# A recurrent attention with two expert layers on one Trainium2 core: the first pair of heads prepared head by head, its phase sums ahead of its decay rows, its inputs through two queues, and spare products in its stage

**Profiler page.** The page is one execution under the profiler, slowest core; times in us unless marked ns, Lnnn a source line. Parts: engine busy times, 40 slices in busy tenths (PEclk is TensorE's granted clock), DMA queues, the critical chain, the costliest instruction groups (busy, mean ns, idle before and its releaser), DMA issues.

```text
span 1347.7 us, 28894 instructions
## 1 busy us (share of the span) xinstructions
PE 1249.4 (93%) x12130; PEld 1089.7 (81%) x12130; DVE 703.8 (52%) x1011; ACT 661.0 (49%) x1227; POOL 178.7 (13%) x164
## 2 busy tenths in 40 slices
PE   2799999999999998999999999999998699999996
PEld 2688888888888887788888888888886599999996
DVE  3699999999999989411211111111123344444442
ACT  7688888888888866112222222212222244444442
POOL 1000000000000000111232332313234111111111
PEclk9799999999999999999999999999999799999998
DMA  5115555566555426400010010000002233334333
GB/s 116 37 37 160 162 153 154 150 172 185 175 171 149 140 66 230 141 0 24 0 47 1 12 36 1 24 1 18 6 4 79 59 131 132 137 136 133 132 138 114
DMA packets 198641, 126.83 MB, mean 94 GB/s; under 512 B 159340, under 2 KB 178579, under 8 KB 198528
## 3 DMA queue, kind: packets, MB, share of 16 engines
q1 hardware_dynamic: 194176, 115.72, 29.0%
q0 software_dynamic: 4352, 9.47, 1.9%
HBM read 73.04 MB, written 53.70 MB: 94 GB/s over the span
## 4 chain that ended last, share of the span: by engine, by line
PE 57%; DMA 1%; issue 1%; POOL 1%; ACT 0%; POOLq 0%; DVE 0%; ACTq 0%
PE m_x L1383 11%; PE m_a L1372 11%; PE m_b L1372 11%; PE e_h L1479 10%; PE e_y L1491 10%; PE m_tr L1404 1%; PE e_tr L1465 1%; DMA xe<-xs_scratch 1%; PE m_tr L1397 1%; PE m_tr L1390 0%; POOL xs_scratch L1179 0%; PE m_a L1404 0%; DMA xs_scratch<-x2s,pos 0%; POOL pl L1190 0%; POOL out L1210 0%
## 5 line engine op out<-in xcount | busy, mean ns | idle before, releaser
L1287 DVE TENSOR_TENSOR pr<-asb,m_b 128x512 f32<-128x512 f32 x72 | 49.6, 688 | 352.2 <-ACT asb L1106 352.2
L1106 ACT COPY asb<-m_a 128x512 f32<-128x512 f32 x72 | 42.3, 587 | 356.9 <-PE m_b L1372 356.9
L777 PE MATMUL score<-QK 96*64 96x32 f32 x5376 | 184.6, 225 | 15.1 <-DVE QK L583 6.6
L777 PEld LDWEIGHTS score<-QK 96*64 96x64 f32 x5376 | 172.7, 140 | 29.4 <-DVE QK L583 11.0
L583 DVE TENSOR_TENSOR QK<-QK,E 96x1536 f32<-96x1536 f32 x80 | 140.5, 1756 | 4.8 <-PE score L777 4.8
L1190 POOL TENSOR_TENSOR pl<-pr,ph 128x512 fp32r<-128x512 f32 x72 | 92.7, 1287 | 346.6 <-ACT ph L1112 346.6
L735 PE MATMUL turn<-msk,arena 128*96 128x128 f32 x576 | 90.1, 295 | 45.7 <-ACT arena L347 29.9
L1479 PE MATMUL e_h<-xeh,early 128*128 128x512 f32 x384 | 121.3, 394 | 1.6 <-DVE xel L1331 1.6
L1342 DVE SCALAR_TENSOR_TENSOR hl<-e_h,hh 128x512 fp32r<-128x512 f32 x64 | 44.3, 692 | 149.6 <-ACT hh L1146 149.6
L735 PEld LDWEIGHTS turn<-msk,arena 128*96 128x96 f32 x576 | 60.9, 132 | 62.9 <-issue 20.4
L1383 PE MATMUL m_x<-ph,WH 128*128 128x512 f32 x216 | 90.4, 419 | 0.7 <-POOL pl L1190 0.6
(11 more groups left out here) (224 smaller groups left out, 2830.9 us busy)
## 6 DMA issues: line engine op xcount, KB each, us to landing
xs_scratch<-zeros SPq DMA_DIRECT2D x12, 3072.0 KB, 11.3
raw<-w SPq DMA_DIRECT2D x19, 1536.0 KB, 6.9
xe<-xs_scratch SPq DMA_DIRECT2D x9, 768.0 KB, 6.4
arena<-a_re SPq DMA_DIRECT2D x32, 144.0 KB, 2.8
arena<-a_im SPq DMA_DIRECT2D x32, 144.0 KB, 3.0
arena<-k SPq DMA_DIRECT2D x32, 144.0 KB, 2.8
arena<-q SPq DMA_DIRECT2D x32, 144.0 KB, 3.1
vB<-v SPq DMA_DIRECT2D x64, 72.0 KB, 2.7
```

The source lines that it names most:

```text
L777: last = pe.matmul(score[n % 2][CH * g:CH * g + CH, a * HALF:(a + 1) * HALF], KT[i][0:R2, h, c * CH:(c + 1) * CH], x, start=True, stop=True)
L1106: act.copy(asb[:, n % 2, :], ap_[n % 2][:, 0:TW]).then_inc(s["a_out"], 1)
L1287: dve.tensor_tensor(pr[:, n % 2, :], asb[:, n % 2, :], bp_[n % 2][:, 0:TW], ALU.mult).then_inc(s["prod_done"], 1)
```

**Starting point.**

- median of 3 executions: 1349.62 us (1347.78 to 1354.68)
- the profiled execution: 1349.49 us
- its span (first to last instruction): 1347.7 us
- TensorE busy over the span: 93%
- VectorE, ScalarE busy over the span: 52%, 49%

**Task.**

```python
mag = sqrt(a_re**2 + a_im**2)
scale = minimum(mag, 0.999) / (mag + 1e-06)
a_re_n, a_im_n = a_re * scale, a_im * scale
for t in range(S):
    S_re, S_im = ar * S_re - ai * S_im + outer(k[t], v[t]), ar * S_im + ai * S_re
    y[t] = q[t] @ S_re
x = (a * b) @ w_out            # a = x @ w_a, b = x @ w_b, over 3072 tokens
# then 8 experts, one per token: gate * relu(x @ w1[e]) @ w2[e]
```

**Modification.** It touches only the attention. What it does:

- The loads of re and im of unit 0 are issued head by head, re by SP (semaphores `re_in`, `a_in0`) and im by ScalarE (`im_in`, `a_in0`), the latter ahead of ScalarE's first table load. On SP the masks and matrices come next, then k and q of unit 0, then `load_a(1)`, then k and q of unit 1.
- Stages -2 and -1 are no longer taken from the loop (`for t in STAGES[2:]`); each engine's work in them is written out. The helpers take a head `h`, and work on its 288 columns; head 0 signals semaphores of its own (`..._0`).
- The sign of unit 0 is made by VectorE in two operations with constants (`first_sides`), between `sums` and `magnitude`.
- The phase sums of unit 0 come ahead of its decay rows, in `fill_order` and on TensorE. The four copies of decay rows are VectorE's (`first_rows_out`), between half rotations.
- ScalarE's signs of unit 1 and squares of unit 2 come behind the rows of q of unit 0; VectorE's `sums(2)` goes from the end of stage -1 into stage 0, behind `decay(1)`.
- Spare products: 22 ahead of unit 0's phase sums; in stage 0 seven behind `scores(0, 1)`, six behind `scores(0, 2)`, ten behind `scores(0, 4)`. The single spares among the rows of stage -1 are gone.

```diff
+            if t == -1:
+                fill_order += [("phase", 0, f) for f in both]
+                fill_order += [("r", 0, f) for f in range(4)]
...
-            load_a(0)
-            load_a(1)
+            sp.dma_start(by_chunk(raw["re"][0][:, :])[:, 0], a_re[0, 0].rearrange("(c p) d -> p c d", p=P)).then_inc(s["re_in"], 16)
+            sp.dma_start(by_chunk(raw["re"][0][:, :])[:, 1], a_re[0, 1].rearrange("(c p) d -> p c d", p=P)).then_inc(s["a_in0"], 16)
             sp.dma_start(msk[:, :], masks).then_inc(s["const_in"], 16)
             sp.dma_start(tri[:, :, :], order).then_inc(s["const_in"], 16)
             load_kq(0)
+            load_a(1)
             load_kq(1)
...
+            def first_squares(h):
+                if h == 0:
+                    act.wait_ge(s["re_in"], 16)
+                else:
+                    act.wait_ge(s["a_in0"], 32)
+                act.activation(of_head(sx, h), of_head(raw["re"][0][:, :], h), ACT.Square)
+                if h == 0:
+                    act.wait_ge(s["im_in"], 16)
+                act.activation(of_head(sy, h), of_head(raw["im"][0][:, :], h), ACT.Square).then_inc(first_of("squared", h), 1)
...
+            act.dma_start(by_chunk(raw["im"][0][:, :])[:, 0], a_im[0, 0].rearrange("(c p) d -> p c d", p=P)).then_inc(s["im_in"], 16)
+            act.dma_start(by_chunk(raw["im"][0][:, :])[:, 1], a_im[0, 1].rearrange("(c p) d -> p c d", p=P)).then_inc(s["a_in0"], 16)
             act.preload_act_table_set("natural_log_exp_and_others")
             act.wait_ge(s["bias_set"], 1)
+            for h in both:
+                first_squares(h)
+            roots(0, 0)
+            root_squared(0, 0)
+            act.activation(ax[0], raw["re"][0][:, :], ACT.Abs).then_inc(s["abs_set"], 1)
+            roots(0, 1)
+            root_squared(0, 1)
+            for h in both:
+                reciprocals(0, h)
+                share_of_sum(0, h)
+            act.preload_act_table_set("trig_and_small")
+            for h in both:
+                angle(0, h)
+            share_of_magnitude(0)
+            squares(1)
+            repeat_decay(0)
+            for h in both:
+                turns(0, h)
+                sines(0, h)
+            act.preload_act_table_set("natural_log_exp_and_others")
+            roots(1)
+            for f in both:
+                rows_out("k", KT[0], 0, f)
+            root_squared(1)
+            for f in (2, 3):
+                rows_out("k", KT[0], 0, f)
+            for f in range(4):
+                rows_out("q", QT[0], 0, f)
+            sides(1)
+            reciprocals(1)
+            squares(2)
+            for t in STAGES[2:]:
...
+            def first_sides():
+                dve.tensor_scalar(flip[0][:, :], raw["re"][0][:, :], 0.0, -2.0, ALU.is_lt, ALU.mult).then_inc(s["side_set"], 1)
+                dve.wait_ge(s["side_set"], 1)
+                dve.tensor_scalar(side, flip[0][:, :], -1.2732395447351628, -1.2732395447351628, ALU.mult, ALU.add).then_inc(s["side_set"], 1)
...
+            for h in both:
+                sums(0, h)
+            first_sides()
+            for h in both:
+                magnitude(0, h)
+            for h in both:
+                residue(0, h)
+                half_angle(0, h)
+            for h in both:
+                phase(0, h)
+                half_sums(0, h)
+            decay(0)
+            sums(1)
+            reduced(0, 0)
+            first_rotate(Kr, raw["k"], 0)
+            reduced(0, 1)
+            first_rows_out(0)
+            first_rotate(Qr, raw["q"], 0)
+            first_rows_out(1)
+            first_rows_out(2)
+            first_rotate(Kr, raw["k"], 1)
+            first_rows_out(3)
+            first_rotate(Qr, raw["q"], 1)
+            magnitude(1)
+            dve.wait_ge(s["r_copied"], 4)
...
+                if t == 0:
+                    sums(2)
                 if L:
                     double(t, 1)
...
+            spare_early(-1, 22)
+            pe.wait_ge(s["phase_in_0"], 1)
+            phases(0, 0)
+            pe.wait_ge(s["phase_in"], 1)
+            phases(0, 1)
+            pe.wait_ge(s["r_twice"], 1)
+            for f in range(4):
+                rows("r", 0, f)
...
                 if L:
                     pe.wait_ge(s["updated"], update_no(t, 1))
                     scores(t, 1)
+                if t == 0:
+                    spare_early(t, 7)
...
                     scores(t, 2)
+                if t == 0:
+                    spare_early(t, 6)
...
+                if t == 0:
+                    spare_early(t, 10)
                 if L:
                     pe.wait_ge(s["updated"], update_no(t, 5))
                     scores(t, 5)
```

More of the change, by code:

```diff
@@ L193, in attention @@
         turn_outs, count = [], 0
-        for kind, _, _ in fill_order:
-            count += kind != "phase"
+        for kind, u, _ in fill_order:
+            count += kind != "phase" and (kind, u) != ("r", 0)
             turn_outs.append(count)
@@ L347, in repeat_decay, with turns, sines @@
                 act.copy(rr[:, :, 1, :], rr[:, :, 0, :]).then_inc(s["r_twice"], 1)
[L349 to L356, removed]
+            def turns(u, h=None):
+                act.wait_ge(s["turned"], fill_no["phase", u, 1 if h is None else h] + 1)
+                heads = slice(0, 2) if h is None else slice(h, h + 1)
+                act.activation(nq.bitcast(I32).rearrange("p (h n) -> p h n", h=2)[:, heads], turn[:, heads, 0:NC * DH], ACT.Copy, scale=0.25).then_inc(first_of("n_done", h), 1)
+            def sines(u, h=None):
+                act.wait_ge(first_of("phi_done", h), u + 1)
+                to = cs if h is None else cs[:, NC * h:NC * h + NC]
+                act.activation(to[:, :, 1, :], by_token(of_head(ph, h)), ACT.Sin, scale=QUARTER)
+                step(act.activation(of_head(pa, h), of_head(ph, h), ACT.Abs))
                 settle()
-                act.activation(cs[:, :, 0, :], by_token(pa), ACT.Sin, scale=-QUARTER, bias=bias[:, 3:4]).then_inc(s["cs_done"], 1)
+                act.activation(to[:, :, 0, :], by_token(of_head(pa, h)), ACT.Sin, scale=-QUARTER, bias=bias[:, 3:4]).then_inc(first_of("cs_done", h), 1)
             def rows_out(name, dst, u, f):
@@ L495, in settle, with sums @@
                 dve.wait_ge(s["dve_step"], steps[0] if n is None else n)
[L497 to L503, removed]
+            def sums(u, h=None):
+                dve.wait_ge(first_of("squared", h), u + 1)
+                tt(of_head(m2, h), of_head(sx, h), of_head(sy, h), ALU.add).then_inc(first_of("summed", h), 1)
@@ L515, in half_angle, with residue @@
-            def half_angle(u):
+                if (u, h) == (0, 0):
+                    dve.wait_ge(s["abs_set"], 1)
+                tt(of_head(den, h), m, of_head(ax[u % 2], h), ALU.add).then_inc(first_of("den_done", h), 1)
+            def residue(u, h=None):
+                dve.wait_ge(first_of("z_done", h), u + 1)
+                residue_done.append(step(tt(of_head(z1, h), of_head(den, h), of_head(z0, h), ALU.mult)))
+            def half_angle(u, h=None):
+                z = of_head(z1, h)
@@ L523, in decay, with phase, half_sums, reduced @@
                 stt(out=rr[:, :, 0, :], in0=by_token(mag), scalar=0.999, in1=by_token(hh), op0=ALU.min, op1=ALU.mult).then_inc(s["r_done"], 1)
[L525 to L537 removed]
+            def phase(u, h=None):
+                if u == 0 and h == 0:
+                    dve.wait_ge(s["side_set"], 2)
+                dve.wait_ge(first_of("angle", h), u + 1)
+                turned_done.append(step(tt(of_head(sg, h), of_head(side, h), of_head(al, h), ALU.mult)))
+            def half_sums(u, h=None):
+                heads = slice(0, 2) if h is None else slice(h, h + 1)
+                S = by_chunk(sg)[:, heads]
+                settle(turned_done[-1])
+                tt(pt[:, heads], S[:, :, 0:4:2], S[:, :, 1:4:2], ALU.add).then_inc(first_of("phase_in", h), 1)
+            def reduced(u, h=None):
+                dve.wait_ge(first_of("n_done", h), u + 1)
+                heads = slice(0, 2) if h is None else slice(h, h + 1)
+                stt(out=ph.rearrange("p (h n) -> p h n", h=2)[:, heads], in0=nq.bitcast(I32).rearrange("p (h n) -> p h n", h=2)[:, heads], scalar=-4.0,
+                    in1=turn[:, heads, 0:NC * DH], op0=ALU.mult, op1=ALU.add).then_inc(first_of("phi_done", h), 1)
             def rotate(u):
@@ L628, in _ @@
             last.then_inc(s["bias_set"], 1)
-            for t in STAGES:
+            for h in both:
[23 more added lines that the diff above has]
+            dve.wait_ge(s["r_copied"], 4)
+            for t in STAGES[2:]:
                 L, A2, A1, Y = live(t), live(t + 1), live(t + 2), live(t - 1)
-                if t == -2:
-                    sums(0)
                 if t == 0:
@@ L813, in _ @@
             pe.wait_ge(s["tri_set"], 1)
-            for t in STAGES:
+            spare_early(-1, 22)
[6 more added lines that the diff above has]
```

(12 more changed lines are left out.)

110 lines of the change are left out of this document (56 added, 54 removed).

**Outcome.** New time over old: 0.9933, so faster.

| | before | after |
|---|---|---|
| median | 1349.62 us (1346.75 to 1354.68, 5 runs) | 1341.41 us (1339.17 to 1341.82, 5 runs) |
| ratio | | 0.9933, 95% interval 0.9908 to 0.9958 |
| profiled execution, span | 1347.7 us | 1339.5 us |

The account below looks back on a forecast made before the run. Before 78.09 us it saw a preparation chain with engines mostly idle but ScalarE, then stage 0 at clock 0.71. 1349.5 - 10.1 (preparation) - 3.8 (stage 0) = 1335.5 us; own range 1333 to 1339, with rivals 1332 to 1341.5.

Parts of the forecast that it names:

- the preparation: Work before unit 0's first use (L553, after the change L629): ends at 32.1 us from 42.25, gain 10.1, range 9.0 to 11.5.
- stage 0: Stage after the preparation: 32.0 us from 35.84 through fewer VectorE waits at full clock, gain 3.8, range 0 to 5.0.
- The start and the chain: Loads through phase: first squares 3.7 us for 5.38; phase and half sums at 15.5 (head 0) and 16.2 (head 1).
- The price of the stage at full clock: Stage 0: 27.7 us VectorE busy, 3.65 waiting and 0.3 elsewhere, 31.6 in all.
- ScalarE as the next limit behind the sums: After the phase sums: ScalarE's table load and unit 1's roots hold back its copies of k, TensorE's third k group until 26.25.
- The sums start at 15.5 at full clock: TensorE's phase sums in the preparation: heads end at 17.9 and 20.2 us, in place of 29.17.
- The upper end for L629: Unit 0's first use at 33.2 us if the clock falls, q's rows costing 0.9 more and the scores 1.2.
- the clock has a start to regain: Stage 0: 0.4 us added to 31.6 in case the clock fell before, giving 32.0.
- Rival (a): Clock still falls in stage 0: preparation ends at 33.2, stage 0 stays 35.8 plus 0.76 for sums(2); 1341.2 us, chance 0.14.
- (c): ScalarE stalls in the preparation on unit 1's loads behind k and q; landing at 21 costs 5.4: 1340.9 us, chance 0.05.
- (b): Split by head gains nothing; preparation keeps 6.8 us (2.7 from sums ahead of rows), stage 0 3.8: 1338.9 us, chance 0.08.
- (d): Spares run at 0.5 clock, which never rises from 7 to 85 us; stage 0 takes 49 us: 1356.5, chance 0.03.

Follow-up runs that it names:

- the controls: Two reruns of the changed kernel, with only one register operation added at the program's end: 1337.27 and 1338.47 us, ratios 0.9915 and 0.9926.
- the bridged kernel: Changed kernel with spares in every TensorE pause the traces showed, 31 of them ahead of the phase sums; run twice: 1333.79 and 1333.61 us.
- e7: Changed kernel with ScalarE's copies of k and q ahead of its table load and unit 1's roots, VectorE's magnitude(1) behind the first scores: 1342.34 us.
- e3: Changed kernel without the 23 spares of stage 0, the first 22 kept: 1338.88 us, ratio 0.9918.
- e5: Changed kernel with the decay rows put ahead of the phase sums again: 1344.23 us, ratio 0.9952.
- e6: First run of the changed kernel with spares in every TensorE pause the traces showed: 1333.79 us, ratio 0.9871.
- e1: Changed kernel with 32 spares ahead of the phase sums in place of 22: 1337.16 us, ratio 0.9910.
- e4: Changed kernel with all four loads of unit 0 issued by SP, none by ScalarE: 1337.73 us, ratio 0.9890.
- a1: Second rerun of the changed kernel, with only one register operation added at the program's end: 1338.47 us, ratio 0.9926.
- a0: First rerun of the changed kernel, with only one register operation added at the program's end: 1337.27 us, ratio 0.9915.

**Why the prediction was right or wrong.**

**Right in sign and, just, in the wide range.** The outline was as forecast: a gain before 78 us in two parts that reaches the end, later stages 30.5 us. The sum's terms were too large: for the preparation 10.1 against 5.8 measured (8.4 and 8.6 in the controls), for stage 0 3.8 against 2.1 in all three profiles. Together the controls' 10.5 and 10.7 would give 1339; that their profiled executions took 1335.55 and 1335.43, just the forecast, is luck: the other 3.6 us lie in the rest (1266.0 for 1269.6), which no term counted.

**The start and the chain** were right to 0.9 us. Head 1's inputs landed near 5.3, not 4.9; ScalarE's second half chain and its table load (13.74 for 13.0) carried that on; spares and constants came at the predicted times (7.40 and 14.14 for 7.3 and 14.6). The two sign operations took 0.55 and 0.46, not 0.76. The Trainium skill, "VectorE: DVE Perf Modes", section "Mode 2×_2P — use both read ports for one tensor", gives such operations twice the rate. The whole operations, with their fixed part, went 1.4 and 1.65 times as fast: its direction, not the full factor. But magnitude began at 7.75, right behind ScalarE's squared root, whose row ends at 7.72: the 0.6 us priced there were not on the path.

**The price of the stage at full clock** was right: 31.6 forecast, 31.2 measured twice in the bridged kernel, with the waits of L676 and L600 (before: L600 and L536) at 0.38 and 2.87 for 0.4 and 2.95. That kernel has four spares more at the start of the stage. ScalarE as the next limit behind the sums was right too (e7).

**The step that failed is the clock**, in three places. "The sums start at 15.5 at full clock": they did start at full clock, but the pause ahead of them (0.9 us by the prediction's figures, 2.25 measured) was taken as free, and the first profile lost the clock behind it, so the second sums ended at 24.2 in place of 20.2. The controls kept it and ended them near 21.2. The upper end for L629, 33.2, allowed a fall only late in the thin stretch; all profiles of the changed kernel lay above it (36.48, 33.84, 33.66). And "the clock has a start to regain; I add 0.4": in all three it was at half for 10 of the first 12 us of stage 0, which costs 33.8 - 31.2 = 2.6. The full-clock value of L629, 31.1, was 1.5 short: 32.57 in the bridged kernel, 0.9 of it the chain's delay.

**Rival (a)** forecast 1341.2, and the median is 1341.4, but not by its parts: it had 33.2 and 36.6 where 36.48 and 33.77 were measured. It was right that the first half of stage 0 would still be at half clock; the spares then shortened what followed (3.1 us, e3). Forecast and (a) were not two cases but a scale on which the executions of the same kernel land, as the controls show. (c) fell: ScalarE had unit 1's inputs in time. (b) fell with e5 and e6: the order is worth some 6 us, where (b) had 2.7. (d) had its mechanism partly seen, at a small price: seven spares at half clock in stage 0 ran 3.36 us and held the next scores to 43.05, where the keys were ready at 40.9 (first profile).

**What to carry to other kernels.**

Where TensorE works in bursts with pauses of 1 to 2 us, cost the stage twice, at each clock, and then look at every pause in the stretch, not at the longest: here one pause closed by itself (e1) gained nothing that the times show, while all of them closed gave 4.9 us. Order the preparation for the engine that gates the long product first, and profile the same kernel more than once before a step of 2 to 3 us in one trace is put down to an edit.

**What was not expected of the hardware.**

- The changed kernel lost the clock at 17.6 us in one execution and kept it to 28.7 and 28.5 in two others, though the pauses ahead of the sums differ little. Over the six profiles with the 22 spares and this pause the lengths do sort them: it fell near 17.5 behind 2.25 (after), 2.30 (e3) and 2.43 us (e4), and didn't behind 1.52 (e7), 1.96 (a1) and 2.15 us (a0). With 0.1 us between the two groups, no run tells whether the length decides or the moment at which the pause comes. The changed kernel's times range over 8.7 us (1333.17 to 1341.82), in step with the mean clock. The kernel with closed pauses ranges over 3.9 (1331.97 to 1335.87, eight executions).
- In the expert layers TensorE is busy without a pause from 542 to 1000 us, and still the clock falls, for some 3.5 us at a time. All of these falls behind 560 us, three to five in each of the 14 profiles, come 2.3 to 4.0 us after the start of a group of 24 narrow products (8 columns each, where their neighbours have 512); there are five such groups, and no such fall is elsewhere. The first in the profile after:

```profile
631.37 2.74 PE L1531 MATMUL m_tr<-wgs,xt 128*128 128x8 f32 x24
...
630.00:635.00 5.00, 5.00 (x36) 1.00 0.00 0
635.00:640.00 5.00, 5.00 (x16) 0.66 0.00 0
```

  (The first row is from the timeline, the others are stretches of TensorE.) The Trainium skill, "TensorE: Matmul & The Clock Gate", section "HAM oscillation — how this bites in real kernels", puts falls down to waits without work. Here there was none; the narrow products stand ahead of every fall, but why some groups are passed without one is open, and no run changed them.
- Work on TensorE that nobody reads made the kernel before faster by 5.9 us, although its busy time rose from 1249 to 1261 us.
